# Source of the first pair's row broadcast: one partition of SBUF in place of a copy in memory

### Which function is being tuned?

```python
# q, k, v: (4, 8, 576, 64); s: (4, 8, 576)
scores = scale * np.matmul(q, k.transpose(0, 1, 3, 2))
cum = np.cumsum(np.maximum(s, 0.0), axis=-1)
bias = -(cum[:, :, :, None] - cum[:, :, None, :])
scores = np.where(causal, -1000000000.0, scores + np.minimum(bias, 0.0))
attn = softmax(scores)
x = np.matmul(attn, v)          # then the experts (x @ w1, relu, @ w2), then the mixing layer
```

### Which lines change?

For pair 0 the source of the two broadcasts is the row of `cum` itself, on partition 0 and on partition 1 of SBUF, repeated 128 times by a step of zero. `load_cum(0)` is issued as soon as `cum` is computed; the store to `cum_dram` comes behind it, and the wait for that store now stands ahead of `load_cum(1)`. Pairs 1 to 15 are loaded from memory as before.

```diff
                 for h in range(2):
-                    sp.dma_start(cum_bc[i % 2][:, h, :], cum_dram[2 * i + h:2 * i + h + 1, :].to_broadcast([P, SEQ])).then_inc(cb_in[i % 2], 16)
+                    r = 2 * i + h
+                    if i == 0:
+                        src = cum[r:r + 1, :].unsqueeze(1).to_broadcast([1, P, SEQ])
+                    else:
+                        src = cum_dram[r:r + 1, :].to_broadcast([P, SEQ])
+                    sp.dma_start(cum_bc[i % 2][:, h, :], src).then_inc(cb_in[i % 2], 16)
...
             sp.wait_ge(cum_done, 1)
+            load_cum(0)
             sp.dma_start(cum_dram, cum[:, :]).then_inc(cum_out, 16)
-            sp.wait_ge(cum_out, 16)
-            load_cum(0)
             load_qk(1)
             load_v(0)
+            sp.wait_ge(cum_out, 16)
             load_cum(1)
             load_v(1)
```

### What did one profiled run look like?

The page is one execution under the profiler, slowest core; times in us unless marked ns, Lnnn a source line. Parts: engine busy times, 40 slices in busy tenths (PEclk is TensorE's granted clock), DMA queues, the critical chain, the costliest instruction groups (busy, mean ns, idle before and its releaser), DMA issues.

```text
span 1035.9 us, 16505 instructions
## 1 busy us (share of the span) xinstructions
PE 1004.9 (97%) x5721; PEld 793.0 (77%) x5721; DVE 435.2 (42%) x1076; ACT 315.5 (30%) x798; POOL 364.7 (35%) x514
## 2 busy tenths in 40 slices
PE   6999999998799999999999979999999999999998
PEld 4666666667687777777777768988888888888887
DVE  5667777776444444444444435422121212212111
ACT  4777777772213322213200016411111111111110
POOL 5877766650777755546500014310010001000000
PEclk9999999999699999999999999999999999999999
DMA  6776556522576545445400534020020002001001
GB/s 172 181 188 155 144 143 148 147 52 54 150 237 202 177 145 140 141 132 155 122 22 26 176 100 155 2 61 1 0 65 18 1 1 82 1 1 41 1 1 40
DMA packets 119395, 97.86 MB, mean 94 GB/s; under 512 B 83762, under 2 KB 86195, under 8 KB 119316
## 3 DMA queue, kind: packets, MB, share of 16 engines
q1 hardware_dynamic: 99604, 54.45, 18.9%
q10 hardware_dynamic: 16272, 29.43, 9.9%
q0 software_dynamic: 3440, 12.91, 4.1%
HBM read 79.52 MB, written 17.54 MB: 94 GB/s over the span
## 4 chain that ended last, share of the span: by engine, by line
PE 73%; DVE 2%; DMA 1%; issue 0%; POOL 0%; ACT 0%; DVEq 0%; POOLq 0%
PE ps_hm L1290 19%; PE ps_ym L1306 15%; PE ps_h L979 14%; PE ps_y L994 14%; PE ps_z L1306 4%; PE ps_t L1015 2%; PE ps_z L1000 2%; PE ps_x L955 1%; PE ps_ut L1276 1%; PE ps_prob L707 0%; PE ps_u L1267 0%; DMA x<-ys_dram,slot_flat 0%; DVE in_row L634 0%; DVE x L1172 0%; PE ps_ym L1316 0%
## 5 line engine op out<-in xcount | busy, mean ns | idle before, releaser
L802 POOL TENSOR_TENSOR weights<-xw_raw,weights 128x512 fp32r<-128x512 f32 x112 | 143.5, 1290 | 72.3 <-ACT weights L863 71.2
L1190 DVE SCALAR_TENSOR_TENSOR hT_lo<-ps_hm,hT_hi 128x512 fp32r<-128x512 f32 (+1 forms) x80 | 51.0, 638 | 250.8 <-ACT hT_hi L1245 250.7
L979 PE MATMUL ps_h<-weights,xT_hi 128*128 (+1 forms) x400 | 140.9, 434 | 3.4 <-issue 1.8
L1245 ACT ACTIVATE hT_hi<-ps_hm 128x512 fp32r<-128x512 f32 (+1 forms) x80 | 44.4, 555 | 296.1 <-PE ps_hm L1290 295.9
L994 PE MATMUL ps_y<-weights,hidT_hi 128*128 (+1 forms) x400 | 128.1, 401 | 2.0 <-DVE hidT_lo L938 2.0
L863 ACT CAST weights<-xw_raw 128x512 fp32r<-128x512 f32 x112 | 68.8, 620 | 193.2 <-DMA xw_raw<-in_w 104.8
L1111 POOL DMA_INDIRECT x<-ys_dram,slot_flat x18 | 17.1, 947 | 292.3 <-DMA out_y<-x 182.7
L1290 PE MATMUL ps_hm<-uT_hi,wa_hi 128*128 128x512 f32 (+1 forms) x320 | 119.6, 374 | 0.4 <-DVE wa_lo L1147 0.4
L1290 PE MATMUL ps_hm<-uT_hi,wa_lo 128*128 128x512 f32 (+1 forms) x320 | 117.9, 368 | 0.0
L1290 PE MATMUL ps_hm<-uT_lo,wa_hi 128*128 128x512 f32 (+1 forms) x320 | 117.8, 368 | 0.0
L979 PEld LDWEIGHTS ps_h<-weights,xT_hi 128*128 128x128 f32 x400 | 75.5, 194 | 29.8 <-issue 15.0
(11 more groups left out here) (191 smaller groups left out, 1698.8 us busy)
## 6 DMA issues: line engine op xcount, KB each, us to landing
xw_raw<-in_w ACTq DMA_DIRECT2D x112, 256.0 KB, 2.9
cum_bc<-cum_dram SPq DMA_DIRECT2D x32, 288.0 KB, 3.8
ys_dram<-ys SPq DMA_DIRECT2D x25, 256.0 KB, 2.8
out_y<-x SPq DMA_DIRECT2D x18, 256.0 KB, 2.1
q_raw<-in_q SPq DMA_DIRECT2D x32, 128.0 KB, 2.5
k_raw<-in_k SPq DMA_DIRECT2D x32, 128.0 KB, 2.5
v_raw<-in_v SPq DMA_DIRECT2D x32, 128.0 KB, 2.5
pre_raw<-in_w SPq DMA_DIRECT2D x16, 256.0 KB, 3.2
```

Source lines behind the costliest of these rows:

```text
L802: nc.gpsimd.tensor_tensor(piece(rank, p, 1), w_raw[(k - 1) % RAW], piece(rank, p, 0), ALU.subtract).then_inc(raw_used, 1)
L979: ins = nc.tensor.matmul(ps_h[half][:, :], x[:, xc], weights[:, w], start=(c == 0 and j == 0), stop=(c == DC - 1 and j == 2))
L1190: nc.vector.scalar_tensor_tensor(hT_lo[g % RING][:, 0:w], ps_h[g % 2][:, 0:w], 0.0, hT_hi[g % RING][:, 0:w], ALU.max, ALU.subtract).then_i ...
L1245: nc.scalar.activation(hT_hi[g % RING][:, 0:w], ps_h[g % 2][:, 0:w], ACT.Relu).then_inc(h_hi_done, 1)
```

### How fast was the old version?

| | |
|---|---|
| time, median of 3 runs | 1036.83 us (1034.37 to 1037.87) |
| profiled execution, its own time | 1037.7 us |
| its span in the profile | 1035.9 us |
| PE busy | 1004.9 us (97%) |
| DVE busy | 435.2 us (42%) |
| ACT busy | 315.5 us (30%) |
| POOL busy | 364.7 us (35%) |
| POOL's idle time before the first bias tile, ended by the load of `cum_bc` | 10.5 us |

### What happened to the run time?

The kernel now needs 1.8% more time.

The changed kernel takes 1056.14 us (median of 5 runs, 1054.46 to 1058.0) against 1036.83 us: 1.0185 times as long, with an interval of 1.017 to 1.0199. That is 17.6 to 20.6 us slower. The profiled execution took 1055.18 us (that of before 1037.7) and has a span of 1053.4 us, 17.5 us above that of before.

The account below looks back on a forecast made before the run. The prediction took the slow readout of pair 0's rows from one SBUF partition each to delay the first bias tile by 17 us, with no slack in TensorE to recover it: 1036.8 + 17 = 1054 us, range 1036 to 1062.

Parts of the forecast that it names:

- the store's round trip: Ahead of the first bias tile: 1.78 us leaves the path, broadcasts issue at about 5.45 us, gain at most 1.4 us.
- the sixteen DMA engines share the readout of one partition: Pair 0 broadcasts: if shared, between 3.8 us and 30 us; about 22 us expected, landing near 29.5 us, 17 us later.
- one engine's pace of 19.8 GB/s: Slow bound for reading pair 0's rows: 590 KB would take 30 us, adding 25 us, 1062 us in all.
- TensorE has no slack to win the delay back: Stretches right after the first bias tile: TensorE is 97 to 98% busy, so the delay is not won back.
- Sum: Whole kernel: 1036.8 + 17 = 1054 us; at one engine's pace, +25, 1062.
- Chances: Whole kernel: 0.03 for faster, 0.25 for the same, 0.72 for slower.
- The way to the other side: Pair 0 broadcasts: partition read as fast as memory, landing before cumT; 1.4 us gained, 1035.4 us; chance of faster 0.03.

### Why was the prediction right?

The main cause of the slower time is the readout of one partition. The 128 copies of each row all come from one partition of SBUF, rows 0 and 1 from partitions that share a way out, and this way gives 28.4 GB/s: the 294,912 bytes of the second row took 10.4 us, and the two rows landed at about 18.6 and 29.0 us. GpSimd's first bias tile starts at 29.16 us in place of 12.07, 17.09 us later, and everything behind it moves by about as much. Two variants of the changed kernel show the cause; both read four partitions, 32 copies of each, and differ only in which four. From partitions 0 to 3 the first tile came at 31.48 us and the kernel took 1056.14 us; from 0, 8, 16 and 24 it came at 14.93 us, and the kernel took 1039.79 us.

- Step: the change takes the store's round trip of 1.78 us off the path and issues the broadcasts at about 5.45 us, worth at most 1.4 us. The issue came at 5.47 us. Putting the issues back in the old order, with the broadcasts as slow as in the changed kernel, moved the first tile 1.65 us later, so the round trip is sized right at the first tile. At the end of the kernel it could not be seen: 1055.54 us in the old order, 1056.14 in the new one.
- Step: the sixteen DMA engines share the readout of one partition, which is slow, so the two rows need about 22 us and land near 29.5 us. They landed by 29.0 us, so mechanism and size hold. The way to the size does not: it raised one engine's pace of 19.8 GB/s by a third for requests without gaps, which no row shows, and it passed from an issue at 5.45 us and 22 us of transfer to 29.5 us without naming the 2 us between. Measured were 10.4 us for a row and 2.7 us ahead of the first. The pace is that of the source, not of the engines: with about a third of the DMA share (0.32 in place of 0.91) four neighbouring partitions were read almost as fast, first tile at 31.48 us. As a working from the rows of before, the closeness of 22 us is luck. The Trainium skill (SBUF — State Buffer, "Door 1: The DMA port swizzle") gives about 27 GB/s for one port. The trace agrees, with 27 GB/s moved from 10 to 20 us and 28.4 for the second row.
- Step: TensorE has no slack to win the delay back. From the first bias tile to the last logits took 230.3 us before and 230.9 us after. The delay stays whole: 17.09 us at the first tile, 17.7 at the last logits, 17.5 in the span.
- Sum: 1054 us forecast, 1056.14 measured. The medians lie 19.3 us apart, the two profiled executions 17.5 (1037.7 and 1055.18 us). The 1.8 us between are spread from execution to execution: the profiled one of before lies 0.9 us above its median, that of after 1.0 us below.
- Chances: 0.72 for slower, 0.25 for the same. The time is clear of that of before, 1.7 to 2.0% above it. Where a difference counts only from 2% on, the measured 1.85% and the forecast 1054 us (1.7%) are both still the same, so the 0.72 fits the direction and not such a margin.
- The way to the other side, one partition read as fast as a row of memory, did not happen. Even a source spread over 32 partitions brought no gain: first tile at 11.62 us, 0.45 us earlier than before, and 1039.37 us in all, 0.25% above before (0.14 to 0.37%). So no run reached the gain of up to 1.4 us. In the trace of that kernel ScalarE waits 3.9 us for a weight piece in the second pair where it waited 1.3; that this is the reason was read from the trace, not isolated.

### What carries over to other kernels?

Before a broadcast in SBUF is taken straight from one partition, price the readout of that partition and not the landing of the same load from memory: here 28 GB/s, 10.4 us for 288 KB, against 3.9 us from memory with a store of 1.8 us ahead of it. If the source has to be in SBUF, what counts is whether its partitions share a way out, not how many they are: four side by side gained nothing, four at a step of eight had the first tile 16.55 us earlier, and all 32 had it at 11.62 us; no other choice of partitions was run. A DMA share near 0.9 beside 27 GB/s is a sign of such a jam, but the low GB/s is the surer one: with four partitions side by side the share was only 0.32.

### What did the runs show of the hardware that was not expected?

- SyncE itself is held behind the slow broadcasts: the issue of the store took 7.91 us and that of two loads of `q` 12.93 us, against 0.43 and about 1 us in the kernel before, and 1.18 and 2.70 us with the source on partitions 0, 8, 16 and 24. The store, 72 KB, landed after 22.5 us. Little further time can have come of it, since the stretch from the first bias tile to the last logits grew by 0.6 us only.
- The granted clock reads 1.00, the level of 2.4 GHz, in the stretches from 10 to 30 us, though TensorE did nothing from 11.7 to 31.1 us. The durations do not bear this out. The same four score matmuls (64x384) in the first and the second pair of the kernel before, and in the first pair of the changed one, which in the second pair, at 44.63 us, take 0.92 us as well:

```profile
14.02 1.65 PE L436 MATMUL ps_s<-kT,qT 64*128 64x384 f32 x4 [2.14 <-DVE negmax L329]
...
27.21 0.92 PE L436 MATMUL ps_s<-kT,qT 64*128 64x384 f32 x4
```

```profile
31.11 1.65 PE L441 MATMUL ps_s<-kT,qT 64*128 64x384 f32 x4 [19.40 <-DVE negmax L334]
```

In both kernels TensorE is slow in the first pair, 1.65 us against 0.92, as if at the lower level of 1.2 GHz; that it was this level is read from the durations, and no record says it. So the long gap cost TensorE little of its pace: the kernel before, where it waited 2.1 us there and not 19.4, works through its first pair just as slowly.
